# Batch 0's softmax by halves of the tokens with GpSimd's help, G in a ring of two slices, and its sessions at other chunks

## The chip, the cores and the metric

One core of a Trainium2 chip runs the whole program. The metric is the device time of one execution in microseconds (us). Five engines work on queues of their own: PE (TensorE), DVE (VectorE), ACT (ScalarE), POOL (GpSimd) and SP (SyncE, which here only issues DMAs). They meet at semaphores alone.

## What is computed

Three stages on 8 batches of 8 heads, 512 tokens and 32 states of 64 elements each:

```python
scores = scale * x @ state.T            # per batch and head: 512 x 32
a = softmax(scores, -1); xread = a @ state
a2 = softmax(scale * state @ x.T, -1);  sread = a2 @ x
x = concat([xread, sread], 2)           # 8 x 544 rows of 512
h = x @ w_in                            # 512 -> 2048
x2 = (h - tanh(h)) @ w_out              # 2048 -> 512
logits = x2 @ w_gate                    # 8 experts, the best one is taken
out[e's rows] = gate * (relu(x2 @ w1[e]) @ w2[e])
```

## The kernel before

**Dense part.** `xread` is never formed: since `h = a @ (state @ w_in)`, the kernel makes `G = state @ w_in` for each batch (256 rows of states by 2048 columns) and multiplies it with the softmax `A`. G is made in four slices of 512 columns; the making of one slice is called a session here: 8 matmuls on PE (`make_G`) into PSUM banks 6 and 7, a cast to `G_hi` on ACT (`make_G_hi`), and the remainder `G_lo = G - G_hi` on DVE (`make_G_lo`). All large products are of three parts (hi·hi, hi·lo, lo·hi) of a value split in this way.

A batch has 16 chunks of 128 hidden columns, numbered c over the program and f = 0..15 within a batch t; after the 8 batches come 16 chunks for the state reads. For each chunk PE does `first_product(c)` (6 matmuls of 128x512), two or three chunks later `second_product` (12 matmuls), and then `side_work(c)`: what else falls due at that f. Between the two products stand ACT (`tanh_of`: four activations, then `g_hi_of`), DVE (`h_less_tanh`: L1028, L1031, L1033) and GpSimd (`g_lo`, L583). `first_product(c)` waits for `g_made` of chunk c-2, since h has two PSUM banks. The order on each engine is written out by hand, as one loop over c with conditions on t and f.

Sessions before: slices 1, 2 and 3 at f = 1, 2, 3 of their batch, slice 0 of the next batch at f = 12. G holds all four slices.

**The start.** Batch 0 has nothing to hide behind. SP loads x by halves of the heads (`load_xT`), then slices of w_in and chunks of w_out. PE makes the scores of all 512 tokens (L1188), fills its waits with transposes of the identity (`keep_clock`, L1382), and makes slice 0 of G. DVE does `first_softmax` alone, in two halves h = 0, 1 that are PSUM banks (half of the heads each): transpose, maximum, subtract, (exp on ACT), sum, +1e-9, reciprocal, multiply, transpose back (L909 to L921); then G_lo of slice 0 (L937) and `A_lo` for both halves (L925). GpSimd waits for that and splits chunks 0 and 1 of w_out (L495).

**Expert part.** From about 690 us on, tiles of 128 rows go through their expert's two products; the change has nothing there.

Of the kernel before, what the change touches and what calls it, by code (L numbers as in the profile page):

```python
# [23 lines left out]
def attention_moe_kernel(nc, x_rows, x_cols, state_cols, w_in, w_out, w_gate, w_experts, out):  # L24
    B, _, C, DM = x_rows.shape
    S = x_cols.shape[3]
# [33 lines left out]


    POOL_CHUNKS = (0, 1, 2, 3, 5, 7)
    POOL_AT = {2: 2, 4: 3, 6: 5, 8: 7}
# [21 lines left out]
    with ExitStack() as ctx:  # L85
# [7 lines left out]
        with ExitStack() as dense:  # L93
            G = dense.enter_context(nc.sbuf_tensor("G", [P, 4 * F], F32R))
# [3 lines left out]
        G_hi = G[:, 0:2 * F].rearrange("p (r f) -> p r f", r=2)  # L98
        G_lo = G[:, 2 * F:4 * F].rearrange("p (r f) -> p r f", r=2)
# [27 lines left out]
        xT = xr[:].rearrange("p (k s) -> p k s", k=PAIRS)  # L127
# [105 lines left out]
        S_turned = sem("S_turned")  # L233
        first_step = sem("first_step")
# [120 lines left out]
        def _(sp):  # L355
# [6 lines left out]
            def load_xT(b):  # L362
                for i in range(2):
                    sp.dma_start(xT[:, 2 * i:2 * i + 2, :], x_cols[b, :, 2 * i:2 * i + 2, :]).then_inc(xT_loaded, 16)
# [17 lines left out]
            load_win(0)  # L382
            load_wout(0)
            load_win(1)
# [79 lines left out]
        def _(pool):  # L464
# [27 lines left out]

            def split_chunk(n):
# [60 lines left out]
            pool.wait_ge(A_lo_made, 1)  # L554
            for n in (0, 1):
                split_chunk(n)
# [53 lines left out]
        def _(act):  # L610
# [44 lines left out]
            def make_G_hi(b, nb):  # L655
                act.wait_ge(G_done, NB * b + nb + 1)
                nc.scalar.copy(G_hi[:, :, nb * 512:(nb + 1) * 512], ps[:, 4:6, :] if b + nb == 0 else P01).then_inc(G_hi_made, 1)
# [83 lines left out]
            for h in range(2):  # L741
                act.wait_ge(first_shifted, h + 1)
                nc.scalar.activation(a[:, 512 * h:512 * (h + 1)], a[:, 512 * h:512 * (h + 1)], ACT.Exp, scale=SCALE
                                     ).then_inc(first_exp, 1)
            make_G_hi(0, 0)
            copy_scores(0)
            for h in range(2):
                act.wait_ge(first_back, h + 1)
                nc.scalar.copy(A_hi[0][:, h, :], first_a_back[:, 512 * h:512 * (h + 1)]).then_inc(first_A_hi, 1)
            chunk_hi_of(0)  # L750
            chunk_hi_of(1)

            for c in range(FC * (B + 1)):
# [7 lines left out]
                if t < B:  # L761
                    if 1 <= f < NB:
                        make_G_hi(t, f)
                    if t > 0 and f == 4:
                        divide_sums(t)
                    if t > 0 and f == 6:
# [79 lines left out]
        def _(dve):  # L846
# [43 lines left out]
            def first_softmax():  # L890
# [8 lines left out]
                half = [P, C * H // 2, NS]  # L899

                def of(h):
                    q = slice(C * H // 2 * h, C * H // 2 * (h + 1))
                    return a[:, 512 * h:512 * (h + 1)].rearrange("p (q n) -> p q n", n=NS), m1[:, q], r1[:, q]

                for h in range(2):
                    a3, mx, _ = of(h)
                    if h == 0:
                        dve.wait_ge(scores_done, 1)
                    nc.vector.transpose(a[:, 512 * h:512 * (h + 1)], ps[:, 6 + h, :]).then_inc(first_turned, 1)  # L909
                    dve.wait_ge(first_turned, h + 1)  # L910
                    link(nc.vector.tensor_reduce(mx, a3, AX.X, ALU.max))
                    nc.vector.tensor_tensor(a3, a3, mx.unsqueeze(2).to_broadcast(half), ALU.subtract
                                            ).then_inc(first_shifted, 1)
                for h in range(2):
                    a3, _, sm = of(h)
                    dve.wait_ge(first_exp, h + 1)
                    link(nc.vector.tensor_reduce(sm, a3, AX.X, ALU.add))
                    link(nc.vector.tensor_scalar(sm, sm, 1e-9, None, ALU.add))
                    link(nc.vector.reciprocal(sm, sm))
                    link(nc.vector.tensor_tensor(a3, a3, sm.unsqueeze(2).to_broadcast(half), ALU.mult))  # L920
                    nc.vector.transpose(first_a_back[:, 512 * h:512 * (h + 1)], a[:, 512 * h:512 * (h + 1)]).then_inc(first_back, 1)  # L921
                make_G_lo(0, 0)
                for h in range(2):
                    dve.wait_ge(first_A_hi, h + 1)
                    nc.vector.tensor_tensor(A_lo[0][:, h, :], first_a_back[:, 512 * h:512 * (h + 1)], A_hi[0][:, h, :],  # L925
                                            ALU.subtract).then_inc(first_A_lo, 1)
                dve.sem_inc(A_lo_made, 1)
# [6 lines left out]
            def make_G_lo(b, nb):  # L934
                dve.wait_ge(G_hi_made, NB * b + nb + 1)
                bank = ps[:, 4:6, :] if b + nb == 0 else P01
                nc.vector.tensor_tensor(G_lo[:, :, nb * 512:(nb + 1) * 512], bank, G_hi[:, :, nb * 512:(nb + 1) * 512],  # L937
                                        ALU.subtract).then_inc(G_lo_made, 1)
# [593 lines left out]
```

## Time and profile before

| what | value |
|---|---|
| median of three runs | 1172.46 us (1168.92 to 1172.66) |
| the profiled execution | 1172.58 us, span 1170.7 us |
| PE busy | 1152.4 us, 98% of the span |
| DVE, ACT, POOL busy | 61%, 56%, 44% |
| the chain that ended last | PE 93%, DMA 3%, DVE 2% |

The span is what lies between the first and the last instruction in the profile; 1.9 us of the execution lie around it. Start times in the trace count from the span's start. PE is the engine that the time follows: what the other engines do counts where PE waits for them.

### The profile page before, as it was taken

Reading aid. Unit: us, or ns where it says so; the run is one execution under the profiler, and the core shown is the slowest. Engines: PE = TensorE matmul, PEld = TensorE weight load, DVE = VectorE, ACT = ScalarE, POOL = GpSimd, SP = SyncE. Lnnn points to the kernel's source line nnn. Section 1 sums busy time; section 2 is a strip of 40 time slices with the busy share of each in tenths; the row PEclk is TensorE's granted clock in tenths of the full one; section 3 lists DMA queues with packets and bytes.
Section 4 is the critical chain, followed back from the end, with each engine's and each line's share of the span. In section 5 each row is a group of like instructions: output and inputs, shape, how many; then the busy total and the mean of one; then the engine's idle time right before and its main releaser. Section 6 shows DMA issues by size and latency. Waiting matters only on the chain.

```text
span 1170.7 us, 19944 instructions
## 1 busy us (share of the span) xinstructions
PE 1152.4 (98%) x6528; PEld 917.6 (78%) x6529; DVE 710.2 (61%) x952; ACT 649.9 (56%) x1138; POOL 518.2 (44%) x381
## 2 busy tenths in 40 slices
PE   7999999999999999999999999999999999999997
PEld 5777787777777777777778877888888888878886
DVE  5898888888888888888875776000605041391400
ACT  4777676776767767676665643333343333433432
POOL 3552334433443344433433445444545464554544
PEclk9999999999999999999999999999999999999999
DMA  9200301103012030030110435111424242372311
GB/s 349 103 21 2 111 1 42 70 1 111 1 24 88 1 111 1 2 109 1 37 55 11 134 100 198 36 45 45 160 71 137 81 129 87 117 227 69 100 36 43
DMA packets 54400, 89.72 MB, mean 77 GB/s; under 512 B 16832, under 2 KB 34882, under 8 KB 53316
## 3 DMA queue, kind: packets, MB, share of 16 engines
q1 hardware_dynamic: 35140, 68.76, 18.2%
q0 software_dynamic: 7568, 20.03, 5.1%
q10 hardware_dynamic: 11632, 0.15, 0.5%
q8 instruction: 35, 0.57, 0.2%
q14 instruction: 25, 0.20, 0.1%
HBM read 70.21 MB, written 20.02 MB: 77 GB/s over the span
## 4 chain that ended last, share of the span: by engine, by line
PE 93%; DMA 3%; DVE 2%; ACT 1%; issue 1%; POOL 0%; ACTq 0%; SPq 0%; DVEq 0%; POOLq 0%
PE ps L1179 87%; PE ps L1447 3%; PE ps L1251 1%; DMA Araw<-x_rows,take 1%; PE ps L1382 1%; DVE u L1031 1%; DMA take<-expert_tokens 1%; PE ps L1199 1%; DMA xr<-in_x_cols 0%; DVE u L1033 0%; DVE u L1028 0%; DMA out_rows<-sread,put 0%; ACT u L671 0%; ACT u L668 0%; ACT th L710 0%
## 5 line engine op out<-in xcount | busy, mean ns | idle before, releaser
L1179 PE MATMUL ps<-W,A 128*128 (+1 forms) x1872 | 446.9, 394 | 2.3 <-ACT A L716 1.3
L1179 PEld LDWEIGHTS ps<-W,A 128*128 128x128 f32 x1872 | 345.6, 188 | 72.0 <-issue 3.0
L583 POOL TENSOR_TENSOR g_lo<-u,g_hi 128x512 fp32r<-128x512 f32 (+1 forms) x144 | 178.6, 1240 | 382.3 <-PE ps L1179 269.1
L1179 PE MATMUL ps<-g_hi,wout 128*128 128x512 f32 x1024 | 338.5, 391 | 0.0
L1179 PEld LDWEIGHTS ps<-g_hi,wout 128*128 128x128 f32 x1024 | 192.6, 188 | 41.8 <-POOL g_lo L583 0.9
L1031 DVE COPY_PREDICATED u<-big,th 128x512 f32<-128x512 uint8 (+1 forms) x144 | 206.3, 1433 | 21.5 <-DVE u L1028 13.7
L1179 PE MATMUL ps<-A,G 128*128 128x512 f32 x768 | 205.0, 402 | 4.9 <-DVE u L1033 4.9
L1179 PE MATMUL ps<-g_lo,wout 128*128 128x512 f32 x512 | 199.4, 390 | 0.0
L1179 PEld LDWEIGHTS ps<-A,G 128*128 128x128 f32 x768 | 138.8, 189 | 66.0 <-issue 31.0
L1017 DVE CAST W<-xn 128x1024 fp32r<-128x1024 f32 x28 | 21.5, 768 | 268.5 <-PE ps L1179 268.3
L668 ACT ACTIVATE u<-ps 128x512 f32<-128x512 f32 (+1 forms) x144 | 83.1, 577 | 145.7 <-PE ps L1179 115.1
L1028 DVE SCALAR_TENSOR_TENSOR u<-u,ps 128x512 f32<-128x512 f32 (+1 forms) x144 | 93.7, 650 | 77.7 <-ACT big L672 77.4
L710 ACT ACTIVATE th<-ps 128x1024 f32<-128x1024 f32 x39 | 40.0, 1026 | 138.4 <-PE ps L1179 138.4
L722 ACT ACTIVATE sread<-ps,put 128x512 f32<-128x512 f32 x39 | 26.9, 689 | 162.0 <-PE ps L1179 146.7
L1179 PEld LDWEIGHTS ps<-g_lo,wout 128*128 128x128 f32 x512 | 96.3, 188 | 20.5
L540 POOL TENSOR_TENSOR A<-xx,A 128x512 fp32r<-128x512 f32 x40 | 54.8, 1369 | 115.6 <-ACT xx L706 112.4
L545 POOL TENSOR_TENSOR A<-u,A 128x1024 fp32r<-128x1024 f32 x39 | 98.0, 2514 | 5.3 <-ACT u L717 5.2
L1033 DVE TENSOR_TENSOR u<-ps,u 128x512 f32<-128x512 f32 (+1 forms) x144 | 95.4, 662 | 4.9
L678 ACT CAST g_hi<-u 128x512 fp32r<-128x512 f32 (+1 forms) x144 | 87.5, 607 | 4.7 <-DVE u L1033 4.6
L671 ACT ACTIVATE u<-u 128x512 f32<-128x512 f32 (+1 forms) x144 | 88.0, 611 | 0.0
L534 POOL DMA_INDIRECT out_rows<-sread,put x39 | 46.5, 1191 | 91.2 <-ACT sread L722 86.3
L672 ACT ACTIVATE big<-ps 128x512 uint8<-128x512 f32 (+1 forms) x144 | 83.1, 577 | 0.0
(180 smaller groups left out, 1164.5 us busy)
## 6 DMA issues: line engine op xcount, KB each, us to landing
xn<-in_w_experts SPq DMA_DIRECT2D x32, 512.0 KB, 3.6
xr<-in_x_cols SPq DMA_DIRECT2D x16, 512.0 KB, 4.1
xn<-in_x_rows SPq DMA_DIRECT2D x8, 1024.0 KB, 7.4
x_rows<-xr SPq DMA_DIRECT2D x32, 256.0 KB, 3.9
sp<-in_w_experts SPq DMA_DIRECT2D x16, 512.0 KB, 3.5
xr<-in_w_experts SPq DMA_DIRECT2D x16, 512.0 KB, 4.2
win<-in_w_in SPq DMA_DIRECT2D x4, 1024.0 KB, 12.5
Araw<-in_w_out SPq DMA_DIRECT2D x6, 512.0 KB, 5.3
```

Source lines behind the costliest of these rows:

```text
L534: nc.gpsimd.indirect_dma_start(out, bass.IndirectOffsetOnAxis(ap=put[:, 0:1], axis=0), y_rows, None, bounds_check=TOK - 1, oob_is_err=Fals ...
L540: nc.gpsimd.tensor_tensor(xe_lo.rearrange("p k s -> p (k s)"), xe_raw, xe_hi.rearrange("p k s -> p (k s)"), ALU.subtract).then_inc(xe_lo_m ...
L545: nc.gpsimd.tensor_tensor(he_lo.rearrange("p k s -> p (k s)"), h_raw, he_hi.rearrange("p k s -> p (k s)"), ALU.subtract).then_inc(he_lo_ma ...
L583: nc.gpsimd.tensor_tensor(g_lo[:, c % GR, 0:n], u[:, c % 2, 0:n], g_hi[:, c % GR, 0:n], ALU.subtract).then_inc(g_lo_made, 1)
L668: nc.scalar.activation(u[:, c % 2, 0:n], h, ACT.Tanh, scale=INNER).then_inc(v_made, 1)
L671: nc.scalar.activation(u[:, c % 2, 0:n], u[:, c % 2, 0:n], ACT.Square, scale=OUTER).then_inc(poly_made, 1)
L672: nc.scalar.activation(big[:, c % 2, 0:n], h, ACT.Square, scale=0.5 ** 0.5 / SMALL).then_inc(big_made, 1)
L678: nc.scalar.copy(g_hi[:, c % GR, 0:n], u[:, c % 2, 0:n]).then_inc(g_hi_made, 1)
L1028: nc.vector.scalar_tensor_tensor(uu, uu, 1.0, h, ALU.subtract, ALU.mult).then_inc(near_made, 1)
L1031: nc.vector.copy_predicated(uu, big[:, c % 2, 0:n], tt).then_inc(tanh_chosen, 1)
L1033: nc.vector.tensor_tensor(uu, h, uu, ALU.add).then_inc(g_made, 1)
L1179: return nc.tensor.matmul(o, l, r, start=start, stop=stop)
```

## The change

- **x by halves of the tokens.** `x_cols` is laid out so that each half of 256 tokens, with all heads, is one transfer. The scores of batch 0 are made in two steps (`first_scores(j)`), j = 0 for tokens 0 to 255 into banks 6 and 7, j = 1 into banks 0 and 1.
- **First softmax.** The halves are now j. DVE does j = 0 up to the maximum, GpSimd does its subtraction, its multiplication and its `A_lo`; DVE does all of j = 1, and both transposes back.
- **G.** `G_hi` and `G_lo` hold two slices (a ring: slice nb lies at nb % 2). Slice 1 of batch 0 is made before the first h, into banks 2 and 3; the transfer of its part of w_in goes ahead of chunk 0 of w_out. The other sessions go by `G_step`: batch 0 at f = 3 and 7, batches 1 to 6 at f = 1, 6, 9, batch 7 at f = 1, 6, 8; slice 0 stays at f = 12.
- **Moved with them:** gate logits and `sum_x` from f = 4 to 3, `turn_sread` from 5 to 4, the best expert on DVE from f = 6 to 5, GpSimd's split of chunk 1 of w_out from before the loop to f = 1.
- **Warm-up.** `keep_clock(17)` becomes `keep_clock(1)` between the scores and `keep_clock(2)` after slice 0.

```diff
+    def G_step(t, nb):
+        return (-1, 3, 7)[nb - 1] if t == 0 else (1, 6, 8 if t == B - 1 else 9)[nb - 1]
-    POOL_AT = {2: 2, 4: 3, 6: 5, 8: 7}
+    POOL_AT = {1: 1, 2: 2, 4: 3, 6: 5, 8: 7}
...
             load_xT(0)
             load_win(0)
+            load_win(1)
             load_wout(0)
-            load_win(1)
...
+            pool.wait_ge(first_max, 1)
+            nc.gpsimd.tensor_tensor(a4, a4, first_of(m1[:]), ALU.subtract).then_inc(first_shifted, 1)
+            pool.wait_ge(first_sums, 1)
+            nc.gpsimd.tensor_tensor(a4, a4, first_of(r1[:]), ALU.mult).then_inc(first_scaled, 1)
+            pool.wait_ge(first_A_hi, 1)
+            nc.gpsimd.tensor_tensor(A_lo[0][:, :, 0:S // 2], first_a_back.rearrange("p (r s) -> p r s", r=2)[:, :, 0:S // 2],
+                                    A_hi[0][:, :, 0:S // 2], ALU.subtract).then_inc(first_A_lo, 1)
...
-            pool.wait_ge(A_lo_made, 1)
-            for n in (0, 1):
-                split_chunk(n)
+            split_chunk(0)
...
-                    if 1 <= f < NB:
-                        make_G_hi(t, f)
+                    for nb in range(1, NB):
+                        if f == G_step(t, nb):
+                            make_G_hi(t, nb)
...
-                if 1 <= f < NB and t < B:
-                    if f == 1:
-                        if t > 0:
-                            pe.wait_ge(a2T_copied, t + 1)
-                        else:
-                            pe.wait_ge(ST_copied, 1)
+                for nb in range(1, NB):
+                    if t == B or f != G_step(t, nb):
+                        continue
+                    if nb == 1:
+                        pe.wait_ge(a2T_copied, t + 1)
                         if t >= 2:
                             pe.wait_ge(ranks_read, t - 1)
+                    elif nb == 2:
+                        pe.wait_ge(G_lo_made, NB * t + 2)
+                        if t == 0:
+                            pe.wait_ge(ST_copied, 1)
+                        else:
+                            pe.wait_ge(sread_copied, t + 1)
+                            pe.wait_ge(logits_made, t)
                     else:
-                        pe.wait_ge(G_lo_made, NB * t + f)
+                        pe.wait_ge(G_lo_made, NB * t + 3)
...
             keep_clock(3)
-            scores(0)
+            first_scores(0)
+            keep_clock(1)
+            first_scores(1)
             keep_clock(4)
             pe.wait_ge(win_loaded[0], 16)
             make_G(0, 0)
-            keep_clock(17)
+            keep_clock(2)
+            pe.wait_ge(win_loaded[1], 16)
+            make_G(0, 1)
+            pe.wait_ge(ST_copied, 1)
```

VectorE's queue from its first transpose on, before (xx holds the scores and then a, m the maxima, r the sums):

```order
L909 STREAM_TRANSPOSE xx<-ps 128x512 [waits scores_done]
L911 TENSOR_REDUCE m<-xx 128x16 [waits first_turned]
L912 TENSOR_TENSOR xx<-xx,m 128x512 [waits first_step]
L909 STREAM_TRANSPOSE xx<-ps 128x512
L911 TENSOR_REDUCE m<-xx 128x16 [waits first_turned]
L912 TENSOR_TENSOR xx<-xx,m 128x512 [waits first_step]
L917 TENSOR_REDUCE r<-xx 128x16 [waits first_exp]
L918 TENSOR_SCALAR r<-r 128x16 [waits first_step]
L919 RECIPROCAL r<-r 128x16 [waits first_step]
L920 TENSOR_TENSOR xx<-xx,r 128x512 [waits first_step]
L921 STREAM_TRANSPOSE xx<-xx 128x512 [waits first_step]
L917 TENSOR_REDUCE r<-xx 128x16 [waits first_exp]
```

The same place after, VectorE's queue from its first transpose on:

```order
L945 STREAM_TRANSPOSE xx<-ps 128x2x256 [waits first_scored]
L948 TENSOR_REDUCE m<-xx 128x2x8 [waits first_turned]
L945 STREAM_TRANSPOSE xx<-ps 128x2x256 [waits scores_done]
L950 TENSOR_REDUCE m<-xx 128x2x8 [waits first_turned]
L951 TENSOR_TENSOR xx<-xx,m 128x2x256 [waits first_step]
L956 TENSOR_REDUCE r<-xx 128x2x8 [waits first_exp]
L957 TENSOR_SCALAR r<-r 128x2x8 [waits first_step]
L959 RECIPROCAL r<-r 128x2x8 [waits first_step]
L956 TENSOR_REDUCE r<-xx 128x2x8 [waits first_exp]
L957 TENSOR_SCALAR r<-r 128x2x8 [waits first_step]
L961 RECIPROCAL r<-r 128x2x8 [waits first_step]
L962 TENSOR_TENSOR xx<-xx,r 128x2x256 [waits first_step]
```

The subtraction and the multiplication of the first half are gone from VectorE, and its first two rows no longer wait for the scores of all tokens.

GpSimd's queue after its start-up, before (wout is w_out's split copy, Araw its staging):

```order
L491 DMA expert_tokens<-sread 128x626 [waits blank_made,consts_made]
L495 TENSOR_TENSOR wout<-Araw,wout 128x1024 [waits w_hi_act,A_lo_made]
L495 TENSOR_TENSOR wout<-Araw,wout 128x1024 [waits w_hi_act]
L583 TENSOR_TENSOR g_lo<-u,g_hi 128x512 [waits g_hi_made] x2
L495 TENSOR_TENSOR wout<-xr,wout 128x1024 [waits w_hi_act]
```

GpSimd's queue at the same place, after:

```order
L512 DMA expert_tokens<-sread 128x626 [waits blank_made,consts_made]
L521 TENSOR_TENSOR xx<-xx,m 128x2x256 [waits first_max]
L523 TENSOR_TENSOR xx<-xx,r 128x2x256 [waits first_sums]
L525 TENSOR_TENSOR A<-xx,A 128x2x256 [waits first_A_hi]
L530 TENSOR_TENSOR wout<-Araw,wout 128x1024 [waits w_hi_act]
L616 TENSOR_TENSOR g_lo<-u,g_hi 128x512 [waits g_hi_made]
L530 TENSOR_TENSOR wout<-Araw,wout 128x1024 [waits w_hi_act]
```

Three instructions of the softmax stand ahead of the first split, and the second split stands behind the g_lo of chunk 0 instead of ahead of it.

## Rows read from the trace of the kernel before

**Rows 1.** Waits of PE, whole run: us in total, times, longest.

```profile
PE ps L1179 <- DVE u L1033: 4.9, 4, 2.9
```

**Rows 2.** Timeline of PE, start: start us, us, instruction [idle before <-releaser].

```profile
6.90 1.96 PE L1179 MATMUL ps<-xr,sT 64*32 64x512 f32 x16 [2.45 <-DMA xr<-in_x_cols]
...
22.56 1.09 PE L1179 MATMUL ps<-win,sT 64*32 64x512 f32 x16
26.56 2.63 PE L1179 MATMUL ps<-A,G 128*128 128x512 f32 x6 [2.91 <-DVE u L1033]
```

**Rows 3.** Timeline of DVE, first softmax and chunk 0.

```profile
8.96 0.72 DVE L909 STREAM_TRANSPOSE xx<-ps 128x512 f32<-128x512 f32 x1 [8.84 <-PE ps L1179]
...
10.43 0.69 DVE L912 TENSOR_TENSOR xx<-xx,m 128x512 f32<-128x512 f32 x1
...
18.22 1.19 DVE L937 TENSOR_TENSOR G<-ps,G 128x1024 fp32r<-128x1024 f32 x1
19.33 1.27 DVE L925 TENSOR_TENSOR A<-xx,A 128x512 fp32r<-128x512 f32 x2
...
23.48 0.69 DVE L1028 SCALAR_TENSOR_TENSOR u<-u,ps 128x512 f32<-128x512 f32 x1 [2.87 <-ACT big L672]
24.31 1.47 DVE L1031 COPY_PREDICATED u<-big,th 128x512 f32<-128x512 uint8 x1
25.81 0.69 DVE L1033 TENSOR_TENSOR u<-ps,u 128x512 f32<-128x512 f32 x1
```

**Rows 4.** Timeline of ACT, casts of A and w_out, first tanh.

```profile
15.80 0.62 ACT L749 CAST A<-xx 128x512 fp32r<-128x512 f32 x1
...
18.86 1.99 ACT L661 CAST wout<-Araw 128x1024 fp32r<-128x1024 f32 x2
...
21.28 0.60 ACT L668 ACTIVATE u<-ps 128x512 f32<-128x512 f32 x1 [0.43 <-PE ps L1179]
```

**Rows 5.** Timeline of GpSimd, splits of w_out and a later softmax.

```profile
20.05 5.14 POOL L495 TENSOR_TENSOR wout<-Araw,wout 128x1024 fp32r<-128x1024 f32 x2 [13.36 <-ACT wout L661]
...
69.01 2.37 POOL L508 TENSOR_TENSOR xx<-xx,m 128x1024 f32<-128x1024 f32 x1
```

**Rows 6.** Timeline, DVE beside GpSimd at 35 to 38 and 600 to 604 us.

```profile
35.71 2.41 POOL L495 TENSOR_TENSOR wout<-xr,wout 128x1024 fp32r<-128x1024 f32 x1 [2.52 <-ACT wout L661]
...
37.10 1.04 DVE L851 TENSOR_SCALAR m<-m 128x2 f32<-128x2 f32 x1
...
600.38 1.31 POOL L583 TENSOR_TENSOR g_lo<-u,g_hi 128x512 fp32r<-128x512 f32 x1 [2.84 <-PE ps L1179]
...
600.58 1.15 DVE L1056 TENSOR_TENSOR order<-order,rank_e 128x8 f32<-128x8 f32 x1
...
603.88 0.74 DVE L1031 COPY_PREDICATED u<-big,th 128x512 f32<-128x512 uint8 x1 [0.15 <-DVE u L1028]
```

**Rows 7.** DMAs issued at 0.8 us, and at 3.1: KB, us to landing.

```profile
xr<-in_x_cols SPq DMA_DIRECT2D x1, 512.0 KB, 4.7
sT<-in_state_cols ACTq DMA_DIRECT2D x1, 64.0 KB, 4.8
...
win<-in_w_in SPq DMA_DIRECT2D x1, 1024.0 KB, 11.2
```

**Rows 8.** Stretch of the windows: PE, PEld, DVE, ACT, POOL busy, PEclk, DMA.

```profile
27.00:27.50 0.50, 0.50 (x3) 0.40 (x2) 0.35 (x2) 0.50 (x2) 0.27 (x1) 0.50 1.05 426
```

**Rows 9.** Timeline of DVE and PE, chunks 6 and 7 of batch 3.

```profile
277.96 0.69 DVE L1028 SCALAR_TENSOR_TENSOR u<-u,ps 128x512 f32<-128x512 f32 x1 [0.76 <-ACT big L672]
...
281.11 0.17 DVE L964 TENSOR_REDUCE top<-Araw 128x4 f32<-128x32 f32 x1
...
282.32 0.69 DVE L1028 SCALAR_TENSOR_TENSOR u<-u,ps 128x512 f32<-128x512 f32 x1
...
278.38 1.52 PE L1179 MATMUL ps<-A,G 128*128 128x512 f32 x6
...
282.45 1.52 PE L1179 MATMUL ps<-A,G 128*128 128x512 f32 x6
```

More of the change, by code:

```diff
@@ L97, in attention_moe_kernel @@
         W = sb("W", [P, 2 * EW], F32R)
-        G_hi = G[:, 0:2 * F].rearrange("p (r f) -> p r f", r=2)
-        G_lo = G[:, 2 * F:4 * F].rearrange("p (r f) -> p r f", r=2)
+        G_hi = [G[:, i, 0, :, :] for i in range(2)]
+        G_lo = [G[:, i, 1, :, :] for i in range(2)]
         wout_hi = wout[:, 0:FC * DM].rearrange("p (f n) -> p f n", f=FC)
@@ L233, in attention_moe_kernel @@
         S_turned = sem("S_turned")
+        first_x_loaded = [sem(f"first_x_loaded{j}") for j in range(2)]
+        first_scored = sem("first_scored")
+        first_shifted_dve = sem("first_shifted_dve")
+        first_max = sem("first_max")
+        first_sums = sem("first_sums")
+        first_scaled = sem("first_scaled")
         first_step = sem("first_step")
@@ L740, in _ @@
             load_first_state()
[L741 to L744, printed above, removed]
+            for j in range(2):
+                act.wait_ge(first_shifted if j == 0 else first_shifted_dve, 1)
+                nc.scalar.activation(token_half(a, j), token_half(a, j), ACT.Exp, scale=SCALE).then_inc(first_exp, 1)
+            copy_scores(0)
             make_G_hi(0, 0)
[L746 to L749, printed above, removed]
+            for j in range(2):
+                act.wait_ge(first_back, j + 1)
+                nc.scalar.copy(A_hi[0][:, :, S // 2 * j:S // 2 * (j + 1)], token_half(first_a_back, j)).then_inc(first_A_hi, 1)
+            make_G_hi(0, 1)
             chunk_hi_of(0)
-            chunk_hi_of(1)
             for c in range(FC * (B + 1)):
@@ L897, in link @@
                     dve.wait_ge(first_step, steps[0])
[L899 to L913, printed above, removed]
@@ L922, in first_softmax, with of @@
-                make_G_lo(0, 0)
[L923 to L927, printed above, removed]
+                half = [P, 2, C * H // 4, NS]
+                def of(j):
+                    q = slice(C * H // 4 * j, C * H // 4 * (j + 1))
+                    return (a.rearrange("p (r q n) -> p r q n", r=2, n=NS)[:, :, q, :],
+                            m1[:].rearrange("p (r q) -> p r q", r=2)[:, :, q], r1[:].rearrange("p (r q) -> p r q", r=2)[:, :, q])
@@ new lines, in first_softmax @@
+                for j in range(2):
+                    a4, mx, _ = of(j)
+                    dve.wait_ge(first_scored if j == 0 else scores_done, 1)
+                    nc.vector.transpose(token_half(a, j), first_bank(j)).then_inc(first_turned, 1)
+                    dve.wait_ge(first_turned, j + 1)
+                    if j == 0:
+                        nc.vector.tensor_reduce(mx, a4, AX.X, ALU.max).then_inc(first_max, 1)
+                    else:
+                        link(nc.vector.tensor_reduce(mx, a4, AX.X, ALU.max))
+                        nc.vector.tensor_tensor(a4, a4, mx.unsqueeze(3).to_broadcast(half), ALU.subtract
+                                                ).then_inc(first_shifted_dve, 1)
@@ new lines, in first_softmax @@
+                for j in range(2):
+                    a4, _, sm = of(j)
+                    dve.wait_ge(first_exp, j + 1)
+                    link(nc.vector.tensor_reduce(sm, a4, AX.X, ALU.add))
+                    link(nc.vector.tensor_scalar(sm, sm, 1e-9, None, ALU.add))
+                    if j == 0:
+                        nc.vector.reciprocal(sm, sm).then_inc(first_sums, 1)
+                    else:
+                        link(nc.vector.reciprocal(sm, sm))
+                        link(nc.vector.tensor_tensor(a4, a4, sm.unsqueeze(3).to_broadcast(half), ALU.mult))
@@ new lines, in first_softmax @@
+                for j in range(2):
+                    if j == 0:
+                        dve.wait_ge(first_scaled, 1)
+                    nc.vector.transpose(token_half(first_a_back, j), token_half(a, j)).then_inc(first_back, 1)
+                make_G_lo(0, 0)
+                dve.wait_ge(first_A_hi, 2)
+                nc.vector.tensor_tensor(A_lo[0][:, :, S // 2:S], token_half(first_a_back, 1), A_hi[0][:, :, S // 2:S],
+                                        ALU.subtract).then_inc(A_lo_made, 1)
@@ L929, in make_A_lo @@
+                make_G_lo(0, 1)
             def make_A_lo(b):
@@ L1265, in first_product @@
                 fs = slice(f * P, (f + 1) * P)
+                Gh, Gl = G_hi[f // 4 % 2], G_lo[f // 4 % 2]
+                gs = slice(f % 4 * P, (f % 4 + 1) * P)
                 if t < B:
```

123 lines of the change are left out of this document (74 added, 49 removed).

## The prediction, made before the changed kernel ran

> **What bounds the kernel now.** I read the page first: TensorE is busy for 98% of the span, and the chain that ended last is TensorE's for 93%. So an edit is worth what TensorE waits less, or does less. The list of TensorE's waits comes next: on VectorE's last step of a chunk (L1033) it waits four times, 4.9 us together, and 2.9 of them are one wait [rows 1]. The timeline of TensorE shows where that one is: at 26.56, before the first product of chunk 2 [rows 2]. Behind it TensorE runs from product to product; in batches 1 to 6 the list has no wait at all. The change adds and removes no product and no session, so what it can win lies ahead of 26.56, and what it can lose lies in new waits behind it.
>
> Ahead of 26.56 the timelines of VectorE, ScalarE and GpSimd show one chain. The scores run from 6.90 to 8.86, having waited for x [rows 2]. VectorE takes them at 8.96 and works without a pause until the second of two A_lo ends at 20.60 (19.33 + 1.27) [rows 3]. The tanh of chunk 0 starts 0.68 later, at 21.28 [rows 4]. VectorE takes chunk 0 at 23.48, which is 2.20 after that, and ends it at 26.50 (25.81 + 0.69), and TensorE starts 0.06 later.
>
> **The start of VectorE's chain.** The first half of x was issued at 0.81 and landed 4.7 later, at 5.5; the state at 5.6 [rows 7]. TensorE waited for the second half until 6.90. Now the scores of the first 256 tokens need the first transfer alone: from 5.7, and with half the columns of the 1.96 us a little over half of it, 1.1, to 6.8. Four warm-up transposes (about 0.9 at the pace of that stretch) end at 7.75, and the second half's scores, its x long there, run to about 8.85. So VectorE gets the second half when it got everything before, at 8.95, but has the first half's transpose and maximum behind it by then (6.9 to 8.4).
>
> **VectorE's work from there to A_lo.** Before: 11.64 us (8.96 to 20.60). Gone from the path: transpose and maximum of one half, 1.47 (10.43 - 8.96 [rows 3]); subtraction and multiplication of one half, some 0.65 each with what overlaps of the 0.69; one of the two A_lo, 0.63 (1.27 / 2). Together 3.4.
>
> GpSimd does these three instead. Its broadcast subtraction over 128x1024 took 2.37 [rows 5], so 1.2 for a half. It subtracts from 8.5 to 9.7, and ScalarE's exp of this half ends near 10.4, before VectorE, which transposes, reduces and subtracts the second half until 11.05, wants it for the sum. So the first is hidden. Sum, +1e-9 and reciprocal of the first half take VectorE to 12.2, and GpSimd multiplies from 12.3 to 13.5. Meanwhile VectorE sums the second half to 12.85 and comes to its +1e-9.
>
> Here the two engines meet. At 37.10 the trace has a TENSOR_SCALAR of 128x2 elements that took 1.04 and ended at 38.14, with GpSimd's split ending at 38.12; at 600.58 a TENSOR_TENSOR of 128x8, both inputs in SBUF, took 1.15 and ended at 601.73, with GpSimd's g_lo ending at 601.69 [rows 6]. So such instructions stand until GpSimd's is done. VectorE's +1e-9 then ends at 13.55 instead of 12.9: 0.65 lost. Its multiplication follows with GpSimd idle; both transposes back end by 15.95, ScalarE casts the halves (0.62 each [rows 4]) from 15.45 and 16.1. GpSimd's A_lo takes 16.15 to 17.4, VectorE has done G_lo (1.19 [rows 3]) by 17.0, and its own A_lo, again two SBUF inputs, stands until 17.4 and ends at 18.1: 0.35 lost. The chain is 3.4 - 0.65 - 0.35 = 2.4 shorter: A_lo ends at 18.2 instead of 20.60.
>
> The Trainium skill speaks against this step: "SBUF — State Buffer", section "Who interferes with whom", says that a VectorE instruction with two SBUF inputs, or in a two-port mode, contends with a GpSimd instruction that reads SBUF, and that the second to issue blocks fully. The two pairs of rows agree. By the durations alone (0.69 on 128x512 where GpSimd is idle) the chain would be 3.4 shorter, and the sum about 1168.5; by this rule it is the 2.4 that I take.
>
> **From A_lo to chunk 0.** The last matmuls of the first product are two of 256 columns instead of one of 512: the same 0.68 to the tanh. But the long warm-up between slice 0 and the first product is gone, and TensorE has little to do from 14 to 16. Its granted clock was at half, the lower of its two levels (1.2 GHz), at 27.0 to 27.5, after it had idled for 2.91 [rows 2, 8]. If it falls here too, the tail of the first product is slower by up to 0.35; I take 0.2, between nothing and that. ScalarE is not late: casts to 16.6, the cast of G's slice 1 and that of chunk 0 of w_out, 1.0 each (1.99 / 2 [rows 4]), to 18.5. So tanh starts at 19.1, 2.2 earlier.
>
> **Chunk 0 on VectorE.** Its copy_predicated took 1.47 at 24.31, while GpSimd split two chunks until 25.19 (20.05 + 5.14 [rows 5]); with GpSimd idle it takes 0.74 [rows 6]. In the new order GpSimd splits only chunk 0, from 18.5 or so, 2.4 to 2.6 long, so to 21.1, before VectorE gets to the copy at 22.1. That gains 0.73. G_lo of slice 1 is new ahead of chunk 0, 18.1 to 19.3, and costs nothing, since VectorE idles there until ScalarE is done (2.87 before [rows 3]). g_made of chunk 0 comes at 26.50 - 2.2 - 0.73, or 23.55: 2.95 earlier.
>
> **Behind it.** Slice 1's session (1.09) stood in the idle time at 22.56 [rows 2], so making it earlier saves TensorE nothing there. Slices 2 and 3 of batch 0 are still two sessions in TensorE's busy time, only later. The split of chunk 1 moves into GpSimd's idle time after the first g_lo; its product is due only with the third first product behind it. I followed the queues to f = 8 with these durations. The closest is the g_lo of chunk 3: the session of slice 2 ends near 35, ScalarE's cast and two exps of the tokens take to 37.4, the tanh of chunk 4 and the g_hi to 40.0, GpSimd to 41.3; TensorE, with two first products, a second product and E2's transposes between, wants it at 41.5. The shift of 2.95 should reach TensorE's first wait-free stretch whole.
>
> **Batches 1 to 7.** Slice 2 is now made at f = 6 and used at f = 8, the shortest notice of all. In batch 3 the product of chunk 7 starts at 278.38 and that of chunk 8 at 282.45 [rows 9]; the session goes ahead of the former, so chunk 8 comes at about 283.55. VectorE began chunk 6 at 277.96 after an idle 0.76; the best expert's 1.21 (281.11 to 282.32), now ahead of chunk 6 while the logits' transpose goes one chunk earlier, delays it by some 0.15. Chunk 6 takes 3.15, G_lo 1.2: done at 282.45. That is 1.1 in time. Slice 3 at f = 9 has three chunks of notice. So these batches cost nothing more.
>
> **The sum.** The profiled execution took 1172.58, 0.1 above the median of three, with the lowest run at 1168.92. 1172.58 - 2.95 is 1169.6; against the median 1169.5, which I predict: 0.25% faster. A measurement of this kernel can tell about 0.3%, 3.5 us, from no change, so this would count as no change, though the mechanism works.
>
> **Rivals.**
> 1. *More is won.* Either the waits on GpSimd don't come (VectorE first, or GpSimd shorter), +1.0, or TensorE's clock stays up into chunk 2, whose first product then takes 1.52 instead of 2.63 [rows 9, 2], +1.1. Either gives a gain of about 4.0: 1168.5. For it: the idle time ahead of chunk 2 is cut by other work in another place than before. Against: rows 6, and that the gap there stays near 3 us. The low run of 1168.92 shows that such a difference occurs without any change.
> 2. *GpSimd's half becomes the path.* If its operations on two strided halves take 2.37, as for a whole row set, instead of 1.2, VectorE's +1e-9 and A_lo each stand 1.2 longer: 2.95 - 2.4, so 1172.0. The trace has no such operand on GpSimd, hence the bounds 1.2 and 2.37; I take the lower, since the work is half. The same if the two halves of x land together.
> 3. *The spread sessions stall TensorE.* If G_lo at f = 6 is more than 1.1 late, product 8 waits in seven batches. From 1.5 late on, 7 x 0.42 eats the gain; at 2.1, a copy_predicated once more locked by GpSimd (1.47 against 0.74 [rows 3, 6]) and a late cast, it is 7 x 1.0: 1172.6 - 2.95 + 7.0 = 1176.6, slower. For it: TensorE now also waits there for the state read's copy and the logits. Against: the margin, and that f = 1 to 4, where the sessions stood, get freer.
> 4. *It doesn't do what it says*, that is, the first half waits for all the scores: then 1.47 of the gain is missing, 1171.0. The queue's first row, which waits for the first scores alone, speaks against it; I count it with rival 2.
>
> **How the numbers follow.** My forecast (gain of 2.2 to 3.7) has 0.50, rival 1 0.30, rivals 2 and 4 0.12, rival 3 0.08. Of the forecast's cases a fifth, 0.10, passes 3.5. Faster by over 0.3%: 0.30 + 0.10 = 0.40; within: 0.40 + 0.12 = 0.52; slower: 0.08. The range goes from 1167.3, rival 1 with both its gains (2.95 + 2.1, 1167.5) and a little scatter, to 1172.5, the end of rival 2; the forecast's own is 1168.8 to 1170.3.
>
> **What would show it.** TensorE's idle time for x ends near 5.7; VectorE's first transpose starts at 6.9, its second near 8.95; GpSimd has three 1.2 us instructions between 8.5 and 17.5; a TENSOR_SCALAR on VectorE at 12.9 takes some 0.8; tanh of chunk 0 starts at 19.1; the copy_predicated of chunk 0 takes 0.74; the first product of chunk 2 starts at 23.6 at half the clock; the list of waits has nothing new in batches 1 to 7, whose period stays. I am wrong if GpSimd's instructions take over 1.6, if the tanh starts after 20.5 or before 18.3, or if TensorE waits for a G_lo at f = 8.

## The result, and the profile after

The changed kernel took 1166.05 us (median of 4, 1165.36 to 1166.46) beside 1172.56 for the kernel before: a ratio of 0.9946 [0.9928, 0.9964], 6.5 us faster. The 95% interval in brackets is clear of 1. Run again later it had 1167.21 (median of 6) against 1172.43, 0.9957 [0.9941, 0.9972], or 5.2 us. The forecast was 1169.5, so about half the gain was missed. The profiled execution took 1165.36 with a span of 1163.6, against 1172.58 and 1170.7.

TensorE's waits first (us in total, times, longest):

```profile
PE ps L1222 <- DVE u L1075: 5.1, 4, 3.2
...
PE ps L1222 <- POOL g_lo L616: 0.8, 2, 0.5
...
PE ps L1222 <- DMA sT<-in_state_cols: 0.6, 1, 0.6
```

The wait of [rows 1] is as long as it was (3.2 for 2.9), and nothing new in batches 1 to 7 stands in the list. So the wait was not filled: what ends it comes sooner. TensorE's timeline of the start (start us, us, instruction, idle before), answering to [rows 2], with the first block of 24 matmuls of the expert part as a mark far behind it:

```profile
5.01 1.11 PE L1222 MATMUL ps<-xr,sT 64*32 64x256 f32 x16 [0.56 <-DMA sT<-in_state_cols]
...
7.09 1.11 PE L1222 MATMUL ps<-xr,sT 64*32 64x256 f32 x16
...
22.16 1.66 PE L1222 MATMUL ps<-A,G 128*128 128x512 f32 x6 [3.19 <-DVE u L1075]
...
690.20 5.74 PE L1222 MATMUL ps<-W,A 128*128 128x512 f32 x24
```

The same mark in the kernel before:

```profile
695.43 5.74 PE L1179 MATMUL ps<-W,A 128*128 128x512 f32 x24
```

Chunk 2 starts 4.40 earlier (26.56 to 22.16), and by the mark the lead is 5.23. Its first product took 1.66 instead of 2.63. The windows show the reason (stretch, then PE, PEld, DVE, ACT, POOL busy, the granted clock, DMA share, GB/s): the clock that stood at 0.50 in [rows 8] stays at 1.00, the upper of its two levels (2.4 GHz), although TensorE idles 3.19 here and idled 2.91 there.

```profile
16.00:20.00 4.00, 2.97 (x16) 2.13 (x15) 2.35 (x4) 3.96 (x7) 2.83 (x2) 1.00 1.04 412
20.00:24.00 4.00, 1.66 (x6) 1.05 (x6) 3.67 (x5) 3.28 (x6) 1.20 (x2) 1.00 1.04 394
24.00:28.00 4.00, 3.81 (x17) 3.12 (x18) 2.92 (x4) 3.55 (x6) 4.00 (x3) 1.00 0.76 268
```

VectorE's timeline, answering to [rows 3]:

```profile
6.22 0.72 DVE L945 STREAM_TRANSPOSE xx<-ps 128x512 f32<-128x512 f32 x1 [6.11 <-PE ps L1222]
...
8.31 0.72 DVE L945 STREAM_TRANSPOSE xx<-ps 128x512 f32<-128x512 f32 x1 [0.65 <-PE ps L1222]
...
12.14 0.58 DVE L957 TENSOR_SCALAR r<-r 128x16 f32<-128x16 f32 x1
...
16.11 0.93 DVE L969 TENSOR_TENSOR A<-xx,A 128x512 fp32r<-128x512 f32 x1
...
19.82 0.69 DVE L1070 SCALAR_TENSOR_TENSOR u<-u,ps 128x512 f32<-128x512 f32 x1 [1.65 <-ACT big L708]
20.65 0.73 DVE L1073 COPY_PREDICATED u<-big,th 128x512 f32<-128x512 uint8 x1
21.42 0.69 DVE L1075 TENSOR_TENSOR u<-ps,u 128x512 f32<-128x512 f32 x1
```

GpSimd's, answering to [rows 5]:

```profile
7.75 1.04 POOL L521 TENSOR_TENSOR xx<-xx,m 128x512 f32<-128x512 f32 x1 [1.03 <-DVE m L948]
11.64 1.05 POOL L523 TENSOR_TENSOR xx<-xx,r 128x512 f32<-128x512 f32 x1 [2.85 <-DVE r L959]
15.21 1.28 POOL L525 TENSOR_TENSOR A<-xx,A 128x512 fp32r<-128x512 f32 x1 [2.52 <-ACT A L784]
17.67 2.37 POOL L530 TENSOR_TENSOR wout<-Araw,wout 128x1024 fp32r<-128x1024 f32 x1 [1.17 <-ACT wout L697]
```

ScalarE's first tanh ([rows 4]), and the landing of x and state ([rows 7]):

```profile
17.64 0.60 ACT L704 ACTIVATE u<-ps 128x512 f32<-128x512 f32 x1
```

```profile
xr<-in_x_cols SPq DMA_DIRECT2D x1, 512.0 KB, 4.0
sT<-in_state_cols ACTq DMA_DIRECT2D x1, 64.0 KB, 4.2
```

VectorE's +1e-9 at 12.14 takes 0.58 and ends at 12.72, just behind GpSimd's multiplication beside it (12.69). Its A_lo at 16.11 takes 0.93, with GpSimd's beside it until 16.49. So both are held up, as in [rows 6]. The copy_predicated takes 0.73, free of a split. So the mechanism is the one forecast; four of its numbers are not.

### The profile page after: what moved, and what is told of

It is laid out like the page before. It is cut to its first block, busy times and chain, and to the rows that moved or that the text cites. A ratio compares the mean times of both kernels' runs of the same rounds, so it can differ in the third digit from the quotient of the medians.

```text
span 1163.6 us, 19863 instructions
## 1 busy us (share of the span) xinstructions
PE 1147.0 (99%) x6494; PEld 912.0 (78%) x6495; DVE 702.6 (60%) x949; ACT 650.9 (56%) x1139; POOL 522.3 (45%) x384
## 3 DMA queue, kind: packets, MB, share of 16 engines
q1 hardware_dynamic: 35140, 68.76, 18.3%
## 4 chain that ended last, share of the span: by engine, by line
PE 95%; DVE 3%; ACT 1%; issue 1%; DMA 0%; POOL 0%; DVEq 0%; POOLq 0%; ACTq 0%
PE ps L1222 90%; PE ps L1521 3%; PE ps L1303 1%; DVE u L1073 1%; PE ps L1252 1%; DVE u L1075 0%; DVE u L1070 0%; DMA sT<-in_state_cols 0%; ACT u L707 0%; ACT u L704 0%; POOL g_lo L616 0%; ACT big L708 0%; DVE r L956 0%; DVE xx L892 0%; DVE order L1098 0%
## 5 line engine op out<-in xcount | busy, mean ns | idle before, releaser
L1222 PE MATMUL ps<-A,G 128*128 128x512 f32 (+1 forms) x774 | 204.6, 399 | 6.2 <-DVE u L1075 5.1
```

The source lines that it names most:

```text
L1222: return nc.tensor.matmul(o, l, r, start=start, stop=stop)
```

## The experiments

All kernels in one table, from their profiled executions: when the first product of chunk 2 starts, how long it took, when the expert part's first block of 24 starts, and the time between the first and the third of these columns. Ratios are to the kernel before on the same chip.

| kernel | chunk 2 | took | first block | between | median us, ratio |
|---|---|---|---|---|---|
| before | 26.56 | 2.63 | 695.43 | 668.87 | 1172.56 |
| before_again | 26.47 | 2.00 | 695.53 | 669.06 | 1171.28, 1.0 [0.9991, 1.001] |
| before_loop10 | 26.63 | 2.93 | 695.47 | 668.84 | 1171.99, 0.999 [0.998, 1.0] |
| before_warm | 27.34 | 1.64 | 694.98 | 667.64 | 1170.85, 0.999 [0.9981, 1.0] |
| x_contig | 25.97 | 1.67 | 693.98 | 668.01 | 1172.29, 0.9995 [0.9983, 1.0007] |
| start_only | 21.97 | 2.93 | 692.15 | 670.18 | 1166.37, 0.995 [0.9933, 0.9966] |
| all_scores | 22.71 | 2.26 | 691.55 | 668.84 | 1167.84, 0.9964 [0.9954, 0.9975] |
| no_keep1 | 21.44 | 2.93 | 691.24 | 669.80 | 1167.26, 0.9961 [0.9948, 0.9974] |
| dve_all | 23.16 | 1.66 | 690.96 | 667.80 | 1167.37, 0.9959 [0.9947, 0.9971] |
| after | 22.16 | 1.66 | 690.20 | 668.04 | 1166.05, 0.9946 [0.9928, 0.9964] |
| after_again | 22.34 | 1.65 | 690.22 | 667.88 | 1167.21, 0.9957 [0.9941, 0.9972] |
| after_fill | 22.18 | 1.63 | 689.98 | 667.80 | 1165.67, 0.9939 [0.9919, 0.9959] |
| fill_no_keep1 | 21.45 | 1.66 | 689.29 | 667.84 | 1164.55, 0.9937 [0.9916, 0.9957] |
| fill_no_keep1_b | 21.70 | 1.66 | 689.56 | 667.86 | 1165.19, 0.9938 [0.9921, 0.9954] |

The fifth column falls into two groups: 667.64 to 668.04 where that product took under 1.7, with the clock at 1.00, and 668.84 to 670.18 where it took longer, with a fallen clock (0.50 for a while behind the wait). Up to 695 us a kernel repeats itself to 0.02 to 0.3 us (three pairs in the table), while times scatter by some 4 us, so differences under 2 us are read from the trace here. Each row is one profiled execution, though, and so is its clock.

**before_again**: the kernel before, unchanged, to see whether its profiled execution was typical.

> The kernel before once more, to see what of its trace recurs. Theory A: of the 7.2 us between the two profiled executions some 2 are not the change's: two late gathers in the expert part (TensorE waits at 720 and at 1052 us). They come and go from run to run, so this profile shows another set of them, and its time lies anywhere from 1169 to 1174. Rival B: the changed kernel removes these waits for good, so here they stand at the same two tiles again and every run is above 1171. Both expect the chain of the start as before: g_made of chunk 0 at 26.0 to 26.6, the first product of chunk 2 right behind it.

The clock fell again, and the chain of the start came as before. The gathers of the expert part, for which TensorE waited at 720 and 1052 us in the first profile, were not waited for, and some executions took less than 1171 us (from 1169.89), so rival B is out and that part of the span's difference was chance.

**before_warm**: the clock kept up in the wait of [rows 1].

```diff
+                if c == 1:
+                    keep_clock(6, PY[0])
```

> The kernel before, with 24 transposes of the identity (2.7 us at full clock) on TensorE in the idle time between the first products of chunks 1 and 2, into a bank nobody uses there. Theory A: the granted clock stays at 1.00 over 27 to 30 us, the first product of chunk 2 takes 1.5 to 1.7 instead of 2.63, the second product of chunk 0 ends 0.9 to 1.1 earlier, and every later chunk of the dense part with it: 1 us faster than a run of before whose expert part waits alike. Rival: the second product waits for GpSimd's g_lo at 28.5 anyway, so that no more than 0.4 is won.

The clock stayed at 1.00, but the warm-up loop ahead of the first product ended at 20.81 in this execution (19.61 in the first profile), and the tanh came at 22.47. The lead at the first block is 0.45 to 0.55 instead of 1.0. TensorE's warm-up in the wait, and VectorE's last step of chunk 0:

```profile
24.75 2.84 PE L1383 MATMUL ps<-ident 128*128 128x128 f32 x24
...
26.28 0.69 DVE L1033 TENSOR_TENSOR u<-ps,u 128x512 f32<-128x512 f32 x1
```

VectorE was done at 26.97, but chunk 2 started only at 27.34, behind the transposes: they outlasted the wait by 0.3. So the fifth column (668.87 less 667.64, or 1.2) credits the clock with too much, since the late start also spared TensorE the wait for GpSimd's g_lo behind that product. x_contig below has that wait (0.35) and the clock up, and gives 0.86 (668.87 less 668.01).

**start_only**: the change's start, but G in four slices and the sessions and side work where they were (f = 2, 3 in batch 0, then 1, 2, 3).

```diff
-        return (-1, 3, 7)[nb - 1] if t == 0 else (1, 6, 8 if t == B - 1 else 9)[nb - 1]
+        return (-1, 2, 3)[nb - 1] if t == 0 else nb
...
-            G = dense.enter_context(nc.sbuf_tensor("G", [P, 2, 2, 2, 512], F32R))
+            G = dense.enter_context(nc.sbuf_tensor("G", [P, 4, 2, 2, 512], F32R))
...
```

> The changed kernel's start alone (halves of the tokens, GpSimd's share, slice 1 made early, the shorter warm-up), with G in four slices and the sessions and side work of batches 0 to 7 at their chunks of before (2 and 3 in batch 0; 1, 2, 3 else). Theory A: the ring and the spread sessions are worth nothing, so 1165.4 to 1166.6 as the changed kernel, same period of 75.27 us a batch. Rival B: the spread sessions carry part of the gain, so 1 us or more slower than the changed kernel.

By the median the whole gain is there without the ring, though its four executions spread from 1164.22 to 1169.59 and the profiled one was the slowest. In that one the clock fell, which puts it 1.95 behind the changed kernel at the first block. That the ring costs nothing either is read from the fifth column: with the clock up, the ring's kernels (667.80 to 668.04) lie where x_contig lies (668.01), which has the old sessions. (before_warm, with 667.64, was spared a wait, as said.)

**no_keep1**, **after_fill** and **fill_no_keep1**: without the warm-up between the two halves of the scores, with a warm-up in the wait, and both. The cut shows both edits; no_keep1 has the first alone, after_fill the second.

```diff
             first_scores(0)
-            keep_clock(1)
             first_scores(1)
...
+                if c == 1:
+                    keep_clock(5, P0)
```

> The changed kernel without the four warm-up transposes between the two halves of the scores. Theory A: the second half's x had landed at 6.2 and its scores waited for the transposes until 7.09, so they now start at 6.2 to 6.4, VectorE's second transpose at 7.7 (when it has done the first half) instead of 8.31, and the rest of the start 0.6 earlier: 0.6 us faster than the changed kernel. Rival: the transposes keep TensorE's clock; without them it rises later or falls in the gap ahead of chunk 2, and 1 us is lost again, so 0.4 slower.

> The changed kernel with 20 transposes of the identity (2.3 us at full clock) on TensorE after the first product of chunk 1, where it idles 3.2 us for chunk 0's g. Theory A: whether the granted clock falls in that gap is what separates the changed kernel's runs (up in its profiled run at 1165.4; down in the profiled runs of start_only at 1169.6 and of no_keep1 at 1167.8, whose first product of chunk 2 took 2.93 instead of 1.66). So here the clock stays at 1.00 in every run, the first product of chunk 2 takes 1.5 to 1.7, and the times keep to about 1164.5 to 1166.5. Rival B: the scatter comes from the expert part's gathers, so the times scatter as before, up to 1169.

> The same, and without the four transposes between the halves of the scores. Theory A: both edits add: the second half's chain starts 0.6 earlier and the clock stays up, so 0.6 us faster than after_fill, the fastest version, about 1164.5. Rival: at the start the clock rises later without the four transposes, so the same as after_fill.

TensorE's timeline and a window of no_keep1:

```profile
21.44 2.93 PE L1222 MATMUL ps<-A,G 128*128 128x512 f32 x6 [3.17 <-DVE u L1075]
...
691.24 5.74 PE L1222 MATMUL ps<-W,A 128*128 128x512 f32 x24
```

```profile
22.00:24.00 2.00, 2.00 (x6) 1.58 (x5) 1.85 (x1) 0.98 (x2) 1.89 (x2) 0.50 1.06 397
```

And of fill_no_keep1:

```profile
21.45 1.66 PE L1222 MATMUL ps<-A,G 128*128 128x512 f32 x6 [1.00 <-DVE u L1075]
...
689.29 5.74 PE L1222 MATMUL ps<-W,A 128*128 128x512 f32 x24
```

```profile
22.00:24.00 2.00, 1.64 (x7) 1.05 (x6) 1.86 (x1) 1.49 (x4) 1.88 (x2) 1.00 1.07 397
```

Both get to chunk 2 at 21.44 or 21.45, 0.7 before the changed kernel; then the one with the fallen clock loses 1.95 to the other. That the missing transposes made the clock fall is not shown: start_only has them and fell too. after_fill alone gives 0.2, since the changed kernel's clock was up without it.

**dve_all**: GpSimd's three instructions back on VectorE.

```diff
-            nc.gpsimd.tensor_tensor(a4, a4, first_of(m1[:]), ALU.subtract).then_inc(first_shifted, 1)
...
-            nc.gpsimd.tensor_tensor(a4, a4, first_of(r1[:]), ALU.mult).then_inc(first_scaled, 1)
...
```

> The changed kernel with GpSimd's subtraction, multiplication and A_lo of the first half back on VectorE, in the same halves of the tokens. Theory A: VectorE's chain from its second transpose (8.31) to the last A_lo is longer by 0.61 + 0.72 + 0.6, and shorter by the two waits on GpSimd (0.41 in the TENSOR_SCALAR, 0.25 in A_lo): A_lo ends 1.3 later, at 18.3, and g_made of chunk 0 too, so 1.3 us slower at the same clock. The TENSOR_SCALAR of the second half takes 0.17. Rival: the waits on GpSimd eat its help, so no difference over 0.4.

VectorE's timeline, and a window of the first product:

```profile
13.40 0.18 DVE L946 TENSOR_SCALAR r<-r 128x16 f32<-128x16 f32 x1
...
16.37 1.27 DVE L954 TENSOR_TENSOR A<-xx,A 128x512 fp32r<-128x512 f32 x2
```

```profile
18.00:20.00 2.00, 2.00 (x7) 1.70 (x7) 0.78 (x1) 1.38 (x3) 2.00 (x1) 0.50 0.96 394
```

The +1e-9 takes 0.18 without GpSimd beside it. A_lo ends at 17.64, 0.60 later than after (1.3 was expected), and chunk 2 starts 1.0 later, of which some 0.4 is the first product's tail: the clock stood at half from 15 to 21. The first transpose started 0.23 earlier, so from there to A_lo GpSimd's help is worth 0.83 (11.65 less 10.82). In the changed kernel VectorE idles 0.65 of that for the second half's scores. In no_keep1, where it does not, the stretch is 10.07 (6.25 to 16.32), and the help is worth 1.58.

**all_scores**: VectorE's first transpose waits for the scores of all tokens (what the fourth rival supposed).

```diff
-                    dve.wait_ge(first_scored if j == 0 else scores_done, 1)
+                    dve.wait_ge(scores_done, 1)
```

> The changed kernel with VectorE's first transpose waiting for the scores of all tokens instead of the first half's. Theory A: transpose and maximum of the first half, 1.35, stand behind the second scores again, so all from there on is 1.35 later and the time 1.3 us longer at the same clock. Rival: the chain through win(0), the warm-up transposes and slice 0 is about as late, so less than 0.5.

```profile
7.52 0.72 DVE L945 STREAM_TRANSPOSE xx<-ps 128x512 f32<-128x512 f32 x1 [7.40 <-PE ps L1222]
...
16.66 0.93 DVE L969 TENSOR_TENSOR A<-xx,A 128x512 fp32r<-128x512 f32 x1
```

From the end of the last scores (7.41) to the end of A_lo it is 10.18, against 8.84 after (8.20 to 17.04): the head start is worth 1.34. The second half's scores took 0.66 instead of 1.11 here, for a reason not shown (the granted clock reads 1.00 in both profiles), so chunk 2 is only 0.55 later. At the first block it is 1.35 later: the other 0.8 is the clock, which fell.

**x_contig**: the kernel before, each half of x (by heads, as before) laid out as 512 KB that lie together.

```diff
-sp.dma_start(xT[:, 2 * i:2 * i + 2, :], x_cols[b, :, 2 * i:2 * i + 2, :])
+sp.dma_start(xT[:, 2 * i:2 * i + 2, :], x_cols[b, i, :, :, :])
```

> The kernel before, with x laid out so that each of its two first transfers (half of the heads, all tokens, as before) reads 512 KB that lie together. Theory A (the earlier landing of x in the changed kernel comes from the layout): the halves land 3.8 to 4.2 and 4.8 to 5.0 us after their issue instead of 4.6 to 4.7 and 5.4 to 5.5, VectorE's first transpose starts at 8.3 instead of 8.95, and TensorE's first product of chunk 2 some 0.6 earlier than at 26.5, if the warm-up loop, which moves with it, lets it; time 0.3 to 0.6 us less. Theory B (it comes from the order of the transfers or of the waits): 4.6 to 4.7 and 5.4 to 5.5 as before, and no change in the time.

Its x and state, its VectorE, ScalarE's first tanh and TensorE:

```profile
xr<-in_x_cols SPq DMA_DIRECT2D x1, 512.0 KB, 4.0
sT<-in_state_cols ACTq DMA_DIRECT2D x1, 64.0 KB, 4.2
```

```profile
8.26 0.72 DVE L909 STREAM_TRANSPOSE xx<-ps 128x512 f32<-128x512 f32 x1 [8.15 <-PE ps L1179]
...
18.63 1.27 DVE L925 TENSOR_TENSOR A<-xx,A 128x512 fp32r<-128x512 f32 x2
...
24.45 0.73 DVE L1031 COPY_PREDICATED u<-big,th 128x512 f32<-128x512 uint8 x1
```

```profile
21.43 0.60 ACT L668 ACTIVATE u<-ps 128x512 f32<-128x512 f32 x1 [1.26 <-PE ps L1179]
```

```profile
19.75 3.00 PE L1179 MATMUL ps<-A,G 128*128 128x512 f32 x12
...
25.97 1.67 PE L1179 MATMUL ps<-A,G 128*128 128x512 f32 x6 [2.19 <-DVE u L1033]
```

Theory A holds on the landing: 4.0 instead of 4.7, and the transpose at 8.26. The state, issued beside it, lands at 4.2 instead of 4.8; that is what TensorE waits for first in the changed kernel. But A_lo, done at 19.90 instead of 20.60, brings no earlier tanh (21.43; 21.28 before), because the first product stands behind the warm-up loop until 19.75. In all four profiles with the long loop the tanh comes 1.66 to 1.68 after the loop's end, wherever A_lo lies; so too in the kernel before, where the first product starts at the loop's end:

```profile
19.61 3.03 PE L1179 MATMUL ps<-A,G 128*128 128x512 f32 x12
```

Chunk 2 is 0.6 earlier, since the later copy_predicated meets less of GpSimd's split (0.73 for 1.47), and the clock stayed up, so the first block comes 1.45 earlier. The time does not show it: the median of twelve executions, 1172.29, is that of the kernel before. The profiled one had the longer of the two kinds of expert part told of at the end; what the other eleven had is not known.

**before_loop10**: 40 warm-up transposes instead of 68 ahead of the first product.

```diff
-            keep_clock(17)
+            keep_clock(10)
```

> The kernel before, with 40 warm-up transposes instead of 68 ahead of the first product. Theory A (the loop itself stands in the way of the first product): its matmuls start at 16.5 to 17.5 instead of 19.6 to 20.8, those with A_lo alone are left when A_lo ends at 20.5, and the first tanh starts 0.60 behind that, as in the changed kernel, instead of 0.7 to 1.0; the first product of chunk 2 starts 0.1 to 0.4 earlier. Theory B (what stands between A_lo and the tanh is the same in both kernels): 0.7 to 1.0 stays. Under both the granted clock may fall at the waits between the matmuls, which could cost up to 2 us.

VectorE's A_lo, ScalarE's first tanh and TensorE:

```profile
19.42 1.27 DVE L925 TENSOR_TENSOR A<-xx,A 128x512 fp32r<-128x512 f32 x2
```

```profile
21.29 0.60 ACT L668 ACTIVATE u<-ps 128x512 f32<-128x512 f32 x1 [0.35 <-PE ps L1179]
```

```profile
19.09 3.56 PE L1179 MATMUL ps<-A,G 128*128 128x512 f32 x11 [0.56 <-ACT A L749]
...
26.63 2.93 PE L1179 MATMUL ps<-A,G 128*128 128x512 f32 x6 [2.96 <-DVE u L1033]
```

The first product now waits for data, not for the loop, and the tanh comes 0.60 after A_lo (20.69 to 21.29), as in the changed kernel; with the long loop it was 0.68, 1.04, 1.90 and 1.53 in four profiles. Theory A holds on that step. Its other marks failed: the product's matmuls start later than expected (one at 18.05, the others at 19.09), and chunk 2 is not earlier. Against the first profile there was next to nothing to win, the tanh there coming at 21.28; against before_again, with 21.56, a copy_predicated of 1.53 (1.11 there) took it back. The clock fell too.

**after_again** and **fill_no_keep1_b**, side by side.

> The changed kernel unchanged, beside the next kernel. Theory A (the clock behind TensorE's 3.2 us wait stays up in some executions and falls in others): times spread over 2 to 4 us, 1164.5 to 1168.5; the first product of chunk 2 starts at 22.2 in any case and takes 1.66 where the clock holds, 2.9 where it falls. Theory B (the change keeps the clock up by itself): always 1.66, and the spread is within 1.5 us. Ratio to before 0.9945.

> The changed kernel with five rounds of warm-up transposes in TensorE's wait behind the first product of chunk 1, and without those between the two halves of the scores. By theory A the two edits give 0.7 (VectorE's chain starts earlier) and, where the clock falls without them, up to 1.3 more: 0.7 to 2.0 us below the changed kernel, ratio to before 0.9930 to 0.9938, with the first product of chunk 2 at 21.45 and the clock at 1.00. By theory B 0.7 alone.

The clock stayed up in the profile of after_again too. Over its six executions the mean granted clock went from 0.996 to 1.000, so in some it may have fallen (the mean does not say where), but the times (1166.27 to 1169.5) don't follow it: the lowest had 0.996. So the clock alone, which theory A made the cause, does not explain the spread. The version with both edits is 0.64 to 0.93 ahead at the first block. Its ratios, 0.9937 and 0.9938, are the lowest in the table, though the times alone do not part it from the changed kernel. In fill_no_keep1_b the clock fell ahead of the wait, at about 14.6, and the first product ran into it:

```profile
14.10 4.90 PE L1222 MATMUL ps<-A,G 128*128 128x256 f32 x18 [0.15 <-ACT A L784]
```

It took 4.90 for 3.71 in fill_no_keep1, and chunk 2 came at 21.70 instead of the 21.45 expected. The clock was up again behind the transposes in the wait.

## Why the prediction was wrong

The path and the order of events were right. What failed is the size of the terms ahead of chunk 2, which were taken 1.44 too long together, and the choice of the case for the clock, another 0.83. The forecast's own sign of being wrong, a tanh before 18.3, came: 17.64.

**What bounds the kernel, and where the gain lies** held: all of it comes ahead of chunk 2 and from what the clock does there.

**The start of VectorE's chain** failed by 0.65. The second transpose starts at 8.31, not 8.95: I had taken the landing of x over from [rows 7], but the same edit made each transfer's source contiguous, and x_contig shows that this alone lands it 0.7 earlier and the state 0.6 earlier.

**VectorE's chain to A_lo** was mis-sized by 0.5: 8.73 (8.31 to 17.04) instead of 9.25. The order of events was right, the stalls too, but GpSimd's broadcast halves took 1.04 and 1.05, not 1.2, and the stalls cost 0.41 and about 0.3 instead of 0.65 and 0.35. (By the steps as I had them A_lo ended at 18.1; the sum took 18.2.) The Trainium skill, "SBUF — State Buffer", section "Who interferes with whom", says that a VectorE instruction in a two-port mode, which a tensor_scalar can enter, contends with GpSimd, and that the one issued second is blocked. dve_all agrees (the mode itself is not in the profile): the +1e-9 takes 0.18 without GpSimd, and 0.58 after, where GpSimd's multiplication had started before it.

**From A_lo to the tanh** failed by 0.3: 0.60 where I had 0.9 (0.68 and 0.2). The 0.2 stood for a tail at half the clock, but the clock was at 1.00 from 16 to 20. That it stayed up there is luck too: in dve_all and fill_no_keep1_b it fell at about 14.7, and the tanh came 0.98 and 1.31 after A_lo, or 0.38 and 0.71 more than the 0.60: above what I had priced. The remaining 0.08 is the long loop, which had stood in the way, as before_loop10 and x_contig show. That it ended just before A_lo in the one profile I had (0.68) hid this.

**Chunk 0** was right: 0.73 for the copy_predicated, G_lo of slice 1 free. With these, g_made comes at 22.11 instead of 26.50: 0.65 + 2.91 + 0.08 + 0.02 + 0.73 = 4.39, where I had 2.95.

**The clock** failed. My forecast had the first product of chunk 2 start "at half the clock". It ran with the clock at 1.00 in both profiles of the changed kernel, and by the mark at 690 us that is the other 0.83 (5.23 less 4.40). Rival 1 had it, at 1.1, though not with the 1.44 above. Its sum with both its gains, 1167.5, came nearest, but its other gain, no waits on GpSimd, did not happen. That the clock need not stay up is shown by start_only, no_keep1 and all_scores, which idle as long in the same place. So nothing here shows that the change secures these 0.83; as far as the runs go, they are luck.

**The sessions** cost and gain nothing, as said: rival 3 did not happen, and the list of waits has no G_lo at f = 8. Rivals 2 and 4 did not happen either; all_scores gives the fourth's price as 1.34 on VectorE's chain, for 1.47 forecast.

**The sum.** 1.44 and 0.83 make 2.3 of the 3.45 by which the median lies below the forecast. The second comparison (5.2 faster) agrees with the 5.23 of the mark; the further 1.3 of the first I put down to the expert part's scatter (in the two profiled executions its stretch from the first block to the last differed by 1.68), which the change does not touch.

## What to carry to other kernels

When a step is moved, look at what else its edit touches: a layout changed for one reason can land data sooner, and a warm-up dropped for another may have stood in the path in some executions and not in the one you read. Where a span's difference holds scatter, set a mark in the trace behind the last changed instruction and compare there. Whether a clock falls in a gap is a case with its own price, not a small term: forecast both.

## What the runs showed that was not expected

**A TensorE gap of about 3.2 us decides nothing by its length.** With 3.19 idle the clock stayed up in after and after_again; with 3.17 to 3.19 it was down behind the gap in no_keep1, start_only and all_scores. With 2.19 (x_contig) it stayed, with 2.57 to 2.96 (before, before_again, before_loop10) it fell; in dve_all it had fallen ahead of the gap (2.02) and came back within it. By the windows the clock stood at 0.50 for about 3.4 us in all_scores and the kernels of before that fell, and for about 6.8 us in start_only and no_keep1. In the fifth column, against 667.80 to 668.04, the former cost 0.8 to 1.3 and the latter 1.8 to 2.4. What tells the cases apart is open. Behind the gap the clock was up in all four profiles with transposes in it (before_warm, after_fill, and fill_no_keep1 twice).

**The expert part has two paces.** After, one tile of 128 rows takes 12.2535 us (281.83 over 23 tiles):

```profile
758.50 1.03 PE L1521 MATMUL ps<-ident,th 128*128 128x128 f32 x8
...
1040.33 1.03 PE L1521 MATMUL ps<-ident,th 128*128 128x128 f32 x8
```

after_again, the same program, takes 12.2935 (282.75 over 23), at the same granted clock of 1.00:

```profile
759.03 1.03 PE L1521 MATMUL ps<-ident,th 128*128 128x128 f32 x8
...
1041.78 1.03 PE L1521 MATMUL ps<-ident,th 128*128 128x128 f32 x8
```

Of the 14 profiles nine have the first pace and five the second (x_contig, start_only, no_keep1 and after_fill too), which over some 38 tiles is 1.5 us. Late gathers add to it (1.9 in the first profile, at 720 and 1052 us with the waits right behind them), and in six profiles a wait of 0.83 to 0.89 for VectorE's split of an expert's weights near 700 us. So the stretch from the first block to the last varies from 462.3 to 465.0 us whatever the start was. That is a good part of the 4 us by which times scatter, but fourteen profiled executions do not show that it is the cause; what sets the pace was not tried.
